# Linear attention and two expert layers: the transposed keys and queries copied out of PSUM by ScalarE alone

## The edit

VectorE's part of the copies is taken out; in batches 1 to 3 ScalarE copies all 24 groups, as it did in batch 0. The instruction of a copy is the same as before (`nc.scalar.copy` of a 96x512 bank), and TensorE waits for ScalarE's count alone.

```diff
-        ACT_GROUPS = [g for g in range(2 * NG) if g % 2 == 0]
-        DVE_GROUPS = [g for g in range(2 * NG) if g not in ACT_GROUPS]
-
         def copiers(b):
 
-            if isinstance(b, int) and b == 0:
-                return ((act_copied, list(range(2 * NG)), 0),)
-            return ((act_copied, ACT_GROUPS, 2 * NG + (b - 1) * len(ACT_GROUPS)), (dve_copied, DVE_GROUPS, (b - 1) * len(DVE_GROUPS)))
+            return ((act_copied, list(range(2 * NG)), b * 2 * NG),)
...
-            def copy_transposes(b):
-                for g in DVE_GROUPS:
-                    dst, j = (kT, g * JG) if g < NG else (qT, (g - NG) * JG)
-                    dve.wait_ge(transposed, b * 2 * NG + g + 1)
-                    V.tensor_copy(dst[:, :, j:j + JG].rearrange("k p j -> k j p"),
-                                  banks[g % 4][0:C2, :].rearrange("k (j p) -> k j p", j=JG)).then_inc(dve_copied, 1)
...
-                if follow:
-                    copy_transposes(i + 1)
```

More of the change, by code:

```diff
@@ L307, in _attention_phase @@
         act_copied = sem("act_copied")
-        dve_copied = sem("dve_copied")
         scores_ready = sem("scores_ready")
```

## The program it belongs to

```python
batch, n_heads, seq, head_dim = (4, 8, 768, 48)
mag = np.sqrt(a_re * a_re + a_im * a_im)
scale = np.minimum(mag, 0.999) / (mag + 1e-06)
a_re_n, a_im_n = (a_re * scale, a_im * scale)
for t in range(S):
    ar, ai = (a_re_n[:, :, t, :, None], a_im_n[:, :, t, :, None])
    new_re = ar * S_re - ai * S_im
    new_im = ar * S_im + ai * S_re
    kv = np.einsum('bhd,bhe->bhde', k[:, :, t], v[:, :, t])
    S_re, S_im = (new_re + kv, new_im)
    y[:, :, t] = np.einsum('bhd,bhde->bhe', q[:, :, t], S_re)
# then a dense layer with a rational activation on the 3072 tokens, and a mixture of 8 experts
```

## Where the time went without the edit

| what | value |
|---|---|
| time, median of 3 runs | 1147.42 us (1147.33 to 1151.74) |
| the profiled execution: its own time, its span | 1147.44 us, 1145.7 us |
| busy share of the span | DVE 80%, PE 63%, ACT 52%, POOL 54% |
| mean granted TensorE clock | 0.858 |
| batch 0: first copy starts | at 142.69 us |
| batch 1: first copy starts | at 266.71 us |
| batch 2: first copy starts | at 378.35 us |
| batch 3: first copy starts | at 471.57 us |

### One profiled run, no edit

One profiled execution on the slowest core, in us unless ns is written; L12 is line 12 of the kernel. 1 busy time (PEld: TensorE's weight loads), 2 busy tenths in 40 slices (PEclk: granted clock), 3 DMA queues, 4 the chain that ended last, 5 costly groups with the idle time before them and its releaser, 6 DMA issues. The chain is left out here.

```text
span 1145.7 us, 12897 instructions
## 1 busy us (share of the span) xinstructions
PE 725.2 (63%) x4340; PEld 638.0 (56%) x4341; DVE 920.4 (80%) x1059; ACT 595.1 (52%) x852; POOL 616.5 (54%) x562
## 2 busy tenths in 40 slices
PE   0000067535852673594888989997898897898525
PEld 0000046435852663493677877886786786787424
DVE  4868968986788656861999899988989999999462
ACT  4121293225332423462777776865866776876411
POOL 0622673989898951202666446545546545646232
PEclk9999986667755896697999898998998998999758
DMA  6200202222002212332000000001000000000540
GB/s 206 83 7 0 82 4 100 97 56 87 18 14 56 87 32 55 128 121 71 1 1 29 28 1 28 28 1 29 28 0 28 28 0 1 29 1 1 189 142 3
DMA packets 56277, 54.35 MB, mean 47 GB/s; under 512 B 33104, under 2 KB 50512, under 8 KB 53776
## 3 DMA queue, kind: packets, MB, share of 16 engines
q1 hardware_dynamic: 44304, 48.00, 12.9%
q10 hardware_dynamic: 9984, 4.72, 1.7%
q0 software_dynamic: 1920, 0.81, 0.3%
HBM read 42.10 MB, written 16.57 MB: 51 GB/s over the span
## 5 line engine op out<-in xcount | busy, mean ns | idle before, releaser
L1330 POOL TENSOR_TENSOR habs<-lin,habs 128x512 f32<-128x512 f32 x96 | 144.3, 1503 | 116.2 <-ACT lin L1382 87.4
L1322 POOL TENSOR_TENSOR g_lo<-g,g_hi 128x512 fp32r<-128x512 f32 x96 | 127.4, 1327 | 115.5 <-ACT g_hi L1396 115.3
L1597 PE MATMUL pH<-xT_hi,w_in_hi 128*128 128x512 f32 x288 | 127.2, 442 | 66.0 <-DVE g L1469 49.7
L911 PE MATMUL pT<-ident,tilde 128*96 128x128 f32 x192 | 32.2, 318 | 207.6 <-DVE tilde L760 200.2
L1610 PE MATMUL pA<-w_out_hi,g_hi 128*128 128x384 f32 x384 | 134.6, 351 | 16.5 <-ACT rows L1404 11.5
L911 PEld LDWEIGHTS pT<-ident,tilde 128*96 128x96 f32 x192 | 24.4, 147 | 212.2 <-issue 141.8
L1611 PE MATMUL pA<-w_out_lo,g_hi 128*128 128x384 f32 x384 | 133.6, 348 | 0.0
L1612 PE MATMUL pA<-w_out_hi,g_lo 128*128 128x384 f32 x384 | 133.5, 348 | 0.0
L1478 DVE SCALAR_TENSOR_TENSOR g<-g,coef,lin 128x512 f32<-128x512 f32 x96 | 125.9, 1312 | 3.4
L1599 PE MATMUL pH<-xT_hi,w_in_lo 128*128 128x512 f32 x288 | 120.4, 418 | 0.0
L1598 PE MATMUL pH<-xT_lo,w_in_hi 128*128 128x512 f32 x288 | 119.2, 414 | 0.0
(11 more groups left out here) (228 smaller groups left out, 1988.9 us busy)
## 6 DMA issues: line engine op xcount, KB each, us to landing
expert_raw<-in_moe_w_dram SPq DMA_DIRECT2D x4, 1536.0 KB, 9.7
are<-in_a_re_dram SPq DMA_DIRECT2D x4, 1152.0 KB, 5.2
aim<-in_a_im_dram SPq DMA_DIRECT2D x4, 1152.0 KB, 7.7
qin<-in_q_dram SPq DMA_DIRECT2D x4, 1152.0 KB, 5.3
vt<-in_v_dram SPq DMA_DIRECT2D x24, 192.0 KB, 3.8
kin<-in_k_dram SPq DMA_DIRECT2D x4, 1152.0 KB, 7.5
x_cols<-xout ACTq DMA_DIRECT2D x48, 96.0 KB, 2.1
out_dram<-rows SPq DMA_DIRECT2D x6, 768.0 KB, 3.5
```

The costliest lines, as they stand in the source:

```text
L1322: nc.gpsimd.tensor_tensor(g_lo[:, f % RG, :], g[:, f % RG, :], g_hi[:, f % RG, :].bitcast(f32), ALU.subtract).then_inc(g_split, 1)
L1330: nc.gpsimd.tensor_tensor(quad[:, t, :], lin[:, t, :], habs[:, t, :], ALU.mult).then_inc(quad_ready, 1)
L1597: T.matmul(pH[f % 2][:, :], w_in_hi[:, k, fs], xT_hi[:, par, k, :], start=(k == 0), stop=False)
```

## On the chip

The kernel now needs 1.7% more time.

The changed kernel takes 1168.61 us (median of 4 runs, 1165.60 to 1172.76) against 1148.23 us before (4 runs): ratio 1.0174, 95% interval 1.0131 to 1.0217. It is slower by about 20 us, where 12 us were forecast, and outside the range given. The profiled execution after took 1165.60 us, the one before 1147.44 us.

The account below looks back on a forecast made before the run. The prediction took the copies to bound their stretch of the attention's main chain, with one of two copiers removed. Stretches growing 18 us, less 6 us given back, made 12 us, so 1159.5 us; range 1154 to 1166 us.

Parts of the forecast that it names:

- The direction: Whole kernel: slower by over 0.5%, chance 0.88; within 0.5% 0.09, faster by over 0.5% 0.03.
- the terms that the sum had held: Attention, batches 1 to 3: copy stretches grow 18 us together, 6 us given back in VectorE's waits for GpSimd, leaving 12 us.
- During the copies nothing else of the main chain can run, so a slower copying lengthens the path.: Copies of a batch: scores wait for all 24 groups, VectorE for scores or ScalarE's squares; its freed time is waiting.
- The stretch from first copy to first score grows to that of batch 0, by 18 us in three batches.: Batches 1 to 3: stretches of 15.7, 17.3 and 13.3 us grow toward 21.5 us, by about 5.8, 4.2 and 8.2 us.
- Some 6 us of it come back, since GpSimd's chain is not delayed and VectorE's waits for it shrink; batch 3 has no such wait.: VectorE's waits for GpSimd, 5.0 us at 332.12 and 3.6 us at 415.82: 6 of these 8.6 us given back.
- Batch 3 adds its 8.2 us, and the sum is 12 us.: Batch 3's copy stretch: its 8.2 us stay, with no such wait behind it; 18 - 6 = 12 us in all.

## Review

### Why the prediction was wrong: the cost of the pause was left out

The kernel became 20 us slower (1148.23 to 1168.61 us), where 12 us and a range of 1154 to 1166 us had been forecast. The direction and the terms that the sum had held; one term was missing.

- *During the copies nothing else of the main chain can run, so a slower copying lengthens the path.* Right. VectorE, freed of 36 copies, waited instead (once 26.4 us in one piece), and TensorE could not start the scores.
- *The stretch from first copy to first score grows to that of batch 0, by 18 us in three batches.* Right: it became 21.3, 21.5 and 21.0 us, 17.4 us more. Batch 0, in which ScalarE had always copied alone, was a measurement of the change inside the profile before.
- *Some 6 us of it come back, since GpSimd's chain is not delayed and VectorE's waits for it shrink; batch 3 has no such wait.* Right. Both waits vanished, and 5.5 of the 9.8 us that batches 1 and 2 added were gone when batch 3's copies began. With the copies shared again in batch 3 alone, the attention ended 4.4 us later than before the change instead of 21.5 us.
- *Batch 3 adds its 8.2 us, and the sum is 12 us.* This step failed. The sum took the scores behind the copies to run as fast as before, without giving a reason. Batch 3's copies added 7.7 us, and its scores another 9.7 us, which the sum did not have: they ran at half of TensorE's clock.

The main cause that was missed is a pause. While the last banks of batch 3 are copied, TensorE has nothing to do: 1.2 us with two copiers, 2.8 us with one. Behind the longer pause the granted clock fell from 1.00 to 0.50 (from 2.4 to 1.2 GHz), the first eight score products took 2.07 us instead of 1.13 us, and it stayed so for some 20 us. Filling the pause of batches 1 to 3 with 20 useless transposes each kept the clock at 1.00 there and brought the attention's end 9.7 us forward, with the copies as slow as before; the time went from 1168.6 to 1156.4 us. The attention then ended 11.7 us later than before the change, which is the forecast without the missing term. A dense stream of transposes ahead of an unfilled pause did not help (1168.5 us). And a pause of 3.55 us put into the kernel before the change, by three copies into an unused buffer in batch 3, brought the clock down by itself; the attention's end then came 4.9 us later behind batch 3's first score product.

The Trainium skill describes this, for waits on transfers, on the page "TensorE: Matmul & The Clock Gate", in the section "HAM oscillation — how this bites in real kernels": such a wait between bursts of matmuls makes the next burst start cold, that is at the lower clock. The runs here agree in part: in the changed kernel batch 3's first eight score products took 2.07 us, but behind the added pause of 3.55 us the first eight still took 1.16 us and only the next eight 1.97 us.

The profile before had the evidence too. Batch 0, from which the length of the stretch was read, also shows what follows it (windows: the pause, then the scores):

```profile
162.00:164.00 2.00, 0.00 (x0) 0.00 (x0) 0.00 (x0) 2.00 (x4) 1.77 (x7) 1.00 0.01 4
...
166.00:170.00 4.00, 2.68 (x14) 2.38 (x12) 1.96 (x1) 2.85 (x4) 1.12 (x4) 0.50 0.05 12
```

The clock is 1.00 in the pause and 0.50 in the scores. In batch 0 no price of this is seen: from 176 to 190 us the mean granted clock was 0.87 before and 0.52 after, and batch 1's copies still began at the same time (266.71 and 266.56 us). In batch 1 the clock had fallen amid the scores before the change too (0.50 from 288 to 300 us), behind a wait of 4.14 us for VectorE's masks. In batch 3 the masks (the products of scores with the causal mask) are all that VectorE has at first. Batch 2 lost time to the clock as well (its eighth mask came 12.7 us late, its first 7.9 us), but VectorE then found GpSimd's work done, and the delay shrank to 4.1 us by the start of batch 3's keys. It was 4.0 us there with the pauses filled too, so batch 2's half clock cost nothing in the end.

What stays open: in one kernel the clock also fell in batch 2 behind a pause of 1.45 us, behind which it had held in the kernel before, so a short pause is no guarantee; the pause and the dense stream were each tried in one run alone; the half clock lasted 11 us in one case and 20 us in another; and the code behind the attention took 3 us longer in the profiled execution before the change than in the other six profiled.

### What to carry to other kernels

When an engine that evacuates PSUM becomes slower, count not only the longer stretch but also the pause that it leaves TensorE at its end, and read from the profile what the clock does behind pauses of that length. The stretch that runs right behind is where the price falls due: where other engines have slack it is absorbed, where each matmul is waited for it is paid in full. If a batch of the kernel already works in the new way, read its whole course, past the point where it rejoins the others.

### What the runs showed of the hardware that was not expected

- The fall of TensorE's clock need not show in the pause: with a pause of 3.55 us the first eight products behind it still ran at full clock (1.16 us), the next eight at half (1.97 us). Work that goes on at full clock right behind a pause is no sign that the pause was free.
- ScalarE's copy of the same 96x512 bank depends on where the written elements lie. From the start of one copy to the start of the next, it took 0.48 us when they lie side by side (two in 0.96 us) and 0.94 us when they are 72 bytes apart (three in 2.82 us). The kernel's own copies write elements 192 bytes apart, at one per 0.87 us.
